# Rows of k and v of two batches in an idle buffer, gated values in their bank, sums as separate entries

## The edit

Four parts. The rows of k and v of pairs 2 and 3 of batches 1 and 2 get places in y_sb (`roomy`), and the loads are issued earlier; the column of ones that each v tile needs is set there by GpSimd. Batches 3 to 7 get another order of items and other places for them. In the first block the gated value is written to the bank of the value product, not to `hid`, for all rounds but the last; its high and low parts are made from the bank, and the next value product waits until they are. The sums of weights and the sums of tokens are entries of their own in the order, one operation (or two) at a time, in place of one entry with all.

```diff
+LATE_ITEMS = [
+    ("KM", 0), ("KM", 1), ("QT", 0), ("KV", 0), ("QT", 1), ("KV", 1), ("KM", 2), ("QT", 2), ("KM", 3),
...
+ROOMY = 3
+ITEMS = [FIRST_ITEMS] + [MIDDLE_ITEMS] * (ROOMY - 1) + [LATE_ITEMS] * (BATCH - ROOMY)
...
-              (28.3, ("load_x", 0, 1)), (29.2, ("sum_x", 0))]
-    timed += [(3 * (5 + k) + 0.1, ("first_weights", k)) for k in range(3)]
+              (28.3, ("load_x", 0, 1))]
+    timed += [(29.2 + k, ("sum_x", 0, k)) for k in range(4)]
+    for k in range(3):
+        timed += [(10.2 + 6 * k, ("combine", k)), (11.2 + 6 * k, ("combine_more", k))]
+        if k < 2:
+            timed += [(13.2 + 6 * k, ("split_w", k, 1)), (14.2 + 6 * k, ("split_w", k, 2))]
...
+        roomy = y_sb[:, 2:8, :].rearrange("p a b -> p (a b)")
...
+            if b < ROOMY and p >= 2:
+                first = (p - 2) * (k_cols + v_cols)
+                return roomy[:, first:first + k_cols].rearrange("p (t e) -> p t e", t=ST)
...
+        def first_hidden(j):
+
+            return second_bank[:, :] if j < F1 - 1 else hid[:, j % 2, :]
...
+            pool.wait_ge(k_max_ready, 3)
+            pool.wait_ge(item_done, item_no(0, "QT", 5) + 1)
+            for p in (2, 3):
+                pool.memset(v_tile(1, p)[:, :, P:], 1.0).then_inc(filled, 1)
...
             def after_item(b, n):
                 kind, m = ITEMS[b][n]
                 if kind == "KV":
-                    if m >= 2 and b + 1 < BATCH:
-                        load_k(b + 1, m - 2)
-                        load_v(b + 1, m - 2)
-                    elif m < 2 and b:
-                        load_k(b, m + 2)
-                        load_v(b, m + 2)
+                    if b + 1 < ROOMY or (b + 1 == ROOMY and m < 2):
+                        to, number = b + 1, m
+                    elif b < ROOMY:
+                        return
+                    else:
+                        to, number = (b, m + 2) if m < 2 else (b + 1, m - 2)
+                    if to < BATCH:
+                        load_k(to, number)
+                        load_v(to, number)
...
-            for t in range(QRING):
-                load_q(1, t)
+            load_q(1, 0)
+            load_k(1, 2)
+            load_v(1, 2)
+            load_q(1, 1)
+            load_q(1, 2)
+            load_k(1, 3)
+            load_v(1, 3)
...
             def first_tanh(j):
                 if j >= 2:
-                    act.wait_ge(first_h_lo, j - 1)
+                    act.wait_ge(hidden_ready, j - 1)
...
-                act.activation(h[:, j % 4, 0, :], hid[:, j % 2, :], ACT.Copy).then_inc(first_h_hi, 1)
+                act.activation(h[:, j % 4, 0, :], first_hidden(j), ACT.Copy).then_inc(first_h_hi, 1)
...
-                dve.scalar_tensor_tensor(out=hid[:, j % 2, :], in0=hid[:, j % 2, :], scalar=0.5,
+                dve.scalar_tensor_tensor(out=first_hidden(j), in0=hid[:, j % 2, :], scalar=0.5,
...
-                dve.tensor_tensor(h[:, j % 4, 1, :], hid[:, j % 2, :], h[:, j % 4, 0, :].bitcast(F32), ALU.subtract)\
+                dve.tensor_tensor(h[:, j % 4, 1, :], first_hidden(j), h[:, j % 4, 0, :].bitcast(F32), ALU.subtract)\
...
-                        pe.wait_ge(hidden_ready, j)
+                        pe.wait_ge(first_h_lo, j)
                         mm = whole_product(second_bank, 3 * j + 1)
```

More of the change, by code:

```diff
@@ L40 @@
 ]
-LATER_ITEMS = [
+MIDDLE_ITEMS = [
     ("KM", 0), ("KM", 1), ("QT", 0), ("KV", 0), ("KM", 2), ("QT", 1), ("KV", 1), ("KM", 3), ("QT", 2),
@@ L45 @@
 ]
-ITEMS = [FIRST_ITEMS] + [LATER_ITEMS] * (BATCH - 1)
+LATE_ITEMS = [
[3 rows of a table added]
+]
+ROOMY = 3
+ITEMS = [FIRST_ITEMS] + [MIDDLE_ITEMS] * (ROOMY - 1) + [LATE_ITEMS] * (BATCH - ROOMY)
 NITEMS = len(FIRST_ITEMS)
-GAPS = [3.2, 6.2, 6.6, 7.4, 9.2, 9.7, 10.4, 12.2, 12.7, 13.4, 16, 18, 18.8, 19.6, 20.4, 21.4, 22.4, 23.6,
-        26.2, 27.1, 28, 28.9]
+MIDDLE_GAPS = [3.2, 6.2, 6.6, 7.4, 9.2, 9.7, 10.4, 12.2, 12.7, 13.4, 16, 18, 18.8, 19.6, 20.4, 21.4, 22.4,
+               23.6, 26.2, 27.1, 28, 28.9]
+LATE_GAPS = [3.2, 6.2, 6.6, 7.4, 9.7, 10.4, 11.2, 12.7, 13.6, 15, 17.2, 18.6, 19.4, 20.2, 21, 21.8, 22.6,
+             23.6, 26.2, 27.1, 28, 28.9]
 MAX_K = [1.5, 4.5, 7.5, 10.5]
@@ L198, in batch_places @@
     events = []
-    for n, place in enumerate(GAPS):
+    for n, place in enumerate(MIDDLE_GAPS if b < ROOMY else LATE_GAPS):
         events.append((place, ("item", b, n)))
@@ L271, in whole_order @@
             timed.append((where["product", final - 2 - early, 6] + 0.3, ("load_x", pair + 1, 1)))
-            timed.append((where["product", final - 1 - (0 if pair == PAIRS1 else early), 1] + 0.3,
-                          ("sum_x", pair + 1)))
+            if pair == PAIRS1:
+                sums = [(final - 1, 2), (final - 1, 3), (final - 1, 4), (final, 5)]
+            else:
+                sums = [(final - 1 - early, i) for i in (1, 2, 3, 7)]
+            timed += [(where["product", n, i] + 0.3, ("sum_x", pair + 1, k)) for k, (n, i) in enumerate(sums)]
             for i in SEVEN[:-1]:
@@ L377, in v_tile @@
                 return flat.rearrange("p (t e) -> p t e", t=ST)
+            if b < ROOMY and p >= 2:
+                first = (p - 2) * (k_cols + v_cols) + k_cols
+                return roomy[:, first:first + v_cols].rearrange("p (t e) -> p t e", t=ST)
             return v_sb[:, p % 2, :, :]
@@ L503, in loaded, with loaded_kv @@
             return ring[n % size], 16 * (2 * b + n // size)
+        def loaded_kv(b, p, ring, spare_sems):
+            if b < ROOMY and p >= 2:
+                return spare_sems[p - 2], 16 * (b + 1)
+            return ring[p % 2], 16 * (b + 1 if b < ROOMY else 2 * b - ROOMY + 1 + p // 2)
         def kt_uses(b, p):
@@ L582, in scale_q, with combine_two @@
                                    ALU.mult).then_inc(q_ready, 1)
-            def combine_weights(n):
+            def combine_two(n):
                 m = made_before(n)
@@ L593, in combine_weights, with combine_more @@
                                    ALU.subtract).then_inc(combo_step, 1)
+            def combine_more(n):
+                m = made_before(n)
+                of = raw[:, m % 2, :, :]
                 pool.wait_ge(combo_step, 3 * m + 1)
@@ L627, in split_h, with sum_x @@
                                    ALU.subtract).then_inc(h_lo_ready, 1)
-            def sum_x(pair):
+            def sum_x(pair, n):
                 cols = COLS[pair]
                 part = [stage[:, n, :, 0:cols] for n in range(6)]
[L632 to L639, removed]
+                if n == 0:
+                    for half in range(2):
+                        pool.wait_ge(x_in[half], 32 * (pair + 1))
+                    pool.tensor_tensor(part[2], part[4], part[5], ALU.add).then_inc(x_summed, 1)
+                elif n == 1:
+                    pool.wait_ge(x_summed, 4 * pair + 1)
+                    pool.tensor_tensor(part[3], part[2], part[0], ALU.subtract).then_inc(x_summed, 1)
+                elif n == 2:
+                    pool.tensor_tensor(part[4], part[0], part[4], ALU.subtract).then_inc(x_summed, 1)
+                else:
+                    pool.wait_ge(x_summed, 4 * pair + 2)
+                    pool.tensor_tensor(s4(pair), part[1], part[3], ALU.subtract).then_inc(x_summed, 1)
             def split_x(pair, o):
@@ L647, in at_once @@
             def at_once(e):
[L648 to L652, removed]
+                if e[0] == "combine":
+                    combine_two(e[1])
+                elif e[0] == "combine_more":
+                    combine_more(e[1])
+                elif e[0] == "split_w":
+                    split_weights(e[1], e[2])
                 elif e[0] == "sum_x":
-                    sum_x(e[1])
+                    sum_x(e[1], e[2])
                 elif e[0] == "product":
@@ L659, in at_once @@
                     if i == 4 and 0 < n < NGROUPS - 2 and made(n + 2):
-                        combine_weights(n + 2)
+                        combine_two(n + 2)
+                        combine_more(n + 2)
             def next_after(e):
@@ L714, in load_k @@
             def load_k(b, p):
[L715 to L718, removed]
+                if b == 1 and p >= 2:
+                    sp.wait_ge(k_max_ready, 3)
+                    sp.wait_ge(item_done, item_no(0, "QT", 3 if p == 2 else 5) + 1)
+                elif b:
+                    of, last = (b, p - 2) if b >= ROOMY and p >= 2 else (b - 1, p + 2 if b > ROOMY else p)
+                    sp.wait_ge(item_done, NITEMS * of + item_no(of, "KV", last) + 1)
+                load_rows(k_tile(b, p), k, b, p, loaded_kv(b, p, k_in, k_in_spare)[0])
             def load_v(b, p):
-                load_rows(v_tile(b, p), v, b, p, loaded(b, p, v_in, v_in_spare)[0])
+                load_rows(v_tile(b, p), v, b, p, loaded_kv(b, p, v_in, v_in_spare)[0])
             def load_q(b, t):
                 if b:
-                    sp.wait_ge(item_done, NITEMS * b + item_no(b, "QT", t - QRING) + 1 if t >= QRING
```

(14 more changed lines are left out.)

## The computation

```
def _attn_ref(q, k, v):
    q_s = np.exp(q - np.max(q, axis=-1, keepdims=True))
    q_s = q_s / (np.sum(q_s, axis=-1, keepdims=True) + 1e-09)
    k_s = np.exp(k - np.max(k, axis=2, keepdims=True))
    k_s = k_s / (np.sum(k_s, axis=2, keepdims=True) + 1e-09)
    kv = np.einsum('bhsd,bhse->bhde', k_s, v)
    return np.einsum('bhsd,bhde->bhse', q_s, kv)

def _moe_ref(x, w_gate, w_val, w_out):            # d_ff 1536
    g = x @ w_gate
    silu = g * (1.0 / (1.0 + np.exp(-g)))
    return silu * (x @ w_val) @ w_out

def _moe2_ref(x, w1, w2, w3, w_out):              # d_ff 768
    h = np.maximum(np.maximum(x @ w1, x @ w2), x @ w3)
    return h @ w_out
```

## Where the time went without the edit

| what | value |
|---|---|
| median of 3 runs | 1540.58 us (1539.86 to 1545.0) |
| profiled execution, its time | 1540.1 us |
| its span | 1538.3 us, granted clock 0.99 |
| TensorE busy | 1487.2 us, 97% |
| VectorE, ScalarE, GpSimd busy | 53%, 35%, 43% |
| TensorE busy, 0 to 40 us | 32.92 us |
| 40 to 80 us | 31.57 us, clock 0.87 |
| 80 to 120 us | 35.90 us, clock 1.00 |
| 120 to 160 us | 27.50 us, clock 0.87 |
| 160 to 200 us | 38.28 us, clock 1.00 |
| 200 to 240 us | 34.41 us, clock 0.91 |
| 240 to 280 us | 40.00 us, clock 1.00 |

### One profiled run, no edit

The page is one execution under the profiler, slowest core; times in us unless marked ns, Lnnn a source line. Parts: engine busy times, 40 slices in busy tenths (PEclk is TensorE's granted clock), DMA queues, the critical chain, the costliest instruction groups (busy, mean ns, idle before and its releaser), DMA issues.

```text
span 1538.3 us, 20741 instructions
## 1 busy us (share of the span) xinstructions
PE 1487.2 (97%) x7002; PEld 1234.6 (80%) x7002; DVE 814.2 (53%) x1340; ACT 542.9 (35%) x996; POOL 656.0 (43%) x523
## 2 busy tenths in 40 slices
PE   8787989999999999999999999999999999999999
PEld 7675768788788888888888888888788888888898
DVE  5555366674766646665464444634533543543444
ACT  5434254442543424433242223443422322322222
POOL 5557565655632316331162142787813313222211
PEclk9898999999999999999999999999999999999999
DMA  8997567678586675854657555296675575576585
GB/s 232 299 319 235 196 216 240 220 239 270 208 262 206 208 233 158 257 174 153 212 157 235 171 180 184 80 343 238 230 272 191 150 245 194 167 232 189 171 317 190
DMA packets 180375, 333.51 MB, mean 217 GB/s; under 512 B 13872, under 2 KB 68144, under 8 KB 172592
## 3 DMA queue, kind: packets, MB, share of 16 engines
q1 hardware_dynamic: 175088, 322.75, 64.0%
q10 hardware_dynamic: 5184, 9.44, 1.9%
HBM read 256.90 MB, written 75.24 MB: 216 GB/s over the span
## 4 chain that ended last, share of the span: by engine, by line
PE 85%; DVE 4%; POOL 4%; issue 3%; ACT 2%; DMA 1%; SPq 0%; ACTq 0%; DVEq 0%
PE round L1612 12%; PE round L1615 12%; PE round L1614 12%; PE y_bank L1640 8%; PE y_bank L1642 8%; PE y_bank L1641 8%; PE third_bank L1612 5%; PE third_bank L1614 5%; PE third_bank L1615 5%; PE att_bank L1545 3%; PE round L1500 1%; PE round L1501 1%; PE round L1502 1%; ACT xops L1155 1%; PE att_bank L1550 1%
## 5 line engine op out<-in xcount | busy, mean ns | idle before, releaser
L626 POOL TENSOR_TENSOR h<-hid,h 128x512 fp32r<-128x512 f32 (+1 forms) x156 | 201.0, 1290 | 525.5 <-ACT h L1112 525.1
L1612 PE MATMUL round<-xops,wring 128*128 128x512 f32 (+1 forms) x930 | 357.6, 385 | 5.3 <-DVE c L1338 2.8
L1614 PE MATMUL round<-xops,wring 128*128 128x512 f32 (+1 forms) x930 | 353.6, 380 | 0.0
L1615 PE MATMUL round<-xops,wring 128*128 128x512 f32 (+1 forms) x930 | 353.5, 380 | 0.0
L1403 DVE TENSOR_TENSOR y_sb<-y_sb,y_bank 128x512 f32<-128x512 f32 x232 | 158.5, 685 | 229.1 <-PE y_bank L1642 228.7
L1612 PEld LDWEIGHTS round<-xops,wring 128*128 128x128 f32 x930 | 175.2, 188 | 41.6 <-issue 3.6
L1615 PEld LDWEIGHTS round<-xops,wring 128*128 128x128 f32 x930 | 175.4, 189 | 33.5
L1614 PEld LDWEIGHTS round<-xops,wring 128*128 128x128 f32 x930 | 175.4, 189 | 31.7
L1112 ACT ACTIVATE h<-hid 128x512 fp32r<-128x512 f32 (+1 forms) x156 | 95.3, 612 | 206.1 <-DVE hid L1364 125.7
L1640 PE MATMUL y_bank<-h,wout 128*128 128x512 f32 x384 | 151.5, 395 | 0.0
L1641 PE MATMUL y_bank<-h,wout 128*128 128x512 f32 x384 | 149.7, 390 | 0.0
(11 more groups left out here) (194 smaller groups left out, 2585.2 us busy)
## 6 DMA issues: line engine op xcount, KB each, us to landing
wring<-kept SPq DMA_DIRECT2D x216, 512.0 KB, 4.1
wout<-kept_o SPq DMA_DIRECT2D x36, 1024.0 KB, 6.2
wring<-kept SPq DMA_DIRECT2D x108, 256.0 KB, 3.1
stage<-x_dram SPq DMA_DIRECT2D x32, 512.0 KB, 6.0
kept<-wring SPq DMA_DIRECT2D x9, 1792.0 KB, 9.5
kept<-wring SPq DMA_DIRECT2D x12, 1024.0 KB, 6.0
raw<-w_g SPq DMA_DIRECT2D x21, 512.0 KB, 5.2
x_dram<-y_sb SPq DMA_DIRECT2D x36, 256.0 KB, 4.3
```

The source lines that it names most:

```text
L626: pool.tensor_tensor(h[:, t, 1, 0:cols], hid[:, t, 0:cols], h[:, t, 0, 0:cols].bitcast(F32), ALU.subtract).then_inc(h_lo_ready, 1)
L1612: pe.matmul(dst[:, 0:g.cols], hi, x1, start=(i in (1, 5) and c == 0), stop=False, skip_group_check=True)
L1614: pe.matmul(dst[:, 0:g.cols], hi, x2, start=False, stop=False, skip_group_check=True)
L1615: mm = pe.matmul(dst[:, 0:g.cols], lo, x1, start=False, stop=(c == 1), skip_group_check=True)
```

## Forecast, written ahead of the run

The prediction took TensorE, busy 97% of the span, to bound the kernel. Its gains came to 14.5 us, less 4 us given back, for 1530 us, range 1521 to 1541.

## On the chip

The edit saved 1.7% of the run time.

The changed kernel takes 1514.74 us (median of 4 runs, 1513.95 to 1515.72), the kernel before 1540.76 us on the same chip (4 runs, 1539.86 to 1545.0): 26.0 us less, a ratio of 0.9826 with a 95% interval of 0.9807 to 0.9845. The profiled execution has a span of 1512.2 us, against 1538.3 us.

The account below looks back on a forecast made before the run.

Parts of the forecast that it names:

- the 2.8 us wait after the first block: Around the first block's end: token and weight sums in smaller entries should ease GpSimd's queue where TensorE waits; 1 us.
- The step on the rows of k: Batches 1 and 2, load issued at 125.0 us: rows with tiles of their own remove wait and low clock; 7.7 us.
- four other waits: Other waits of the rows-of-k kind, 6.1 us together, hanging on VectorE's queue more than on the load; 1 us.
- The step on the low part of h: First block: reading the value from its bank avoids a subtraction stretched beside GpSimd; 3.1 us plus 1.7 us of clock.
- The step on the late items: From batch 3 on: only the order of items moves, where TensorE is 99% busy; counted as nothing.
- the held bank: First block: each value product now waits for the low part of h before; shares the 4 us given back.
- the crowded DMA engines: Between 40 and 100 us: early loads meet DMA engines already 90 to 100% busy; shares the 4 us given back.
- gaps that stay: VectorE, GpSimd and the clock will leave part of each gap in place; shares the 4 us given back.

## Looking back

### Why the prediction was wrong

The prediction was 1530 us, 10.5 us less than before, in a range of 1521 to 1541 us. The kernel took 1514.7 us, 26.0 us less. The direction was right; what carries the gain was not seen.

**The main cause.** The largest part is that the sums of weights and tokens are separate entries in the order, spread out and in the first block placed earlier, and no longer runs of GpSimd operations that everything behind them must sit out. With these sums put back into one entry each, the changed kernel takes 1532.0 us and loses 17.0 of the 26.0 us; with the separate sums alone, the kernel before gains 10.7 us. By the medians the token sums are 11.5 us of the 17.0 (9.4 us by the traces) and the first block's weight sums 5.5. The prediction gave this part 1 us and placed it at the 2.8 us wait after the first block, which did not move at all.

**The step on the rows of k.** It said that the load waited for at 125 us costs 4.3 us and the low clock behind it 3.4, that both go, and that four other waits give 1 us more: 8.7 us. With the rows in the idle buffer alone the kernel gained 2.6 us by the medians, 3.8 us between the two profiled executions. The cause was read rightly, the size was not: the 4.28 us wait did go, and the round around it took 5.2 us less. But behind it two other chains ended late. ScalarE had stood 6.41 us for a step of q on GpSimd, which lay behind the weights, and with the load out of the way TensorE waited 1.1 us for the result of that chain at the next product. Then it waited 5.1 us for the copy behind the low part of h, and the clock was 0.66 around this wait where it had been 0.83. So 1.7 us of the 3.4 us of low clock only moved. The row that said "6.41 us, released by GpSimd" was in the same window as the one about the load, and was not counted.

**The step on the low part of h.** It said that a subtraction with both inputs in SBUF, stretched from 0.69 to 3.81 us beside GpSimd, costs 4.8 us with the clock, and that reading the value from its bank saves it. With the value back in SBUF the changed kernel loses 5.9 us, the subtraction takes 3.19, 2.35 and 3.00 us in three rounds, and TensorE waits 2.55 and 2.42 us behind the last two. This step holds in its mechanism, and its size is near. One reading in it was off: 0.69 us was what the subtraction took in seven of the other eleven rounds of the kernel before, and in four it took 0.85 to 2.48 us.

**The step on the late items.** It counted nothing for the new order of items from batch 3 on, since TensorE is 99% busy there. But batch 3 begins right after the first block, at some 200 us, where TensorE was busy 34.4 of 40 us at a clock of 0.91. With the old order put back the kernel loses 7.0 us, and a wait of 2.55 us for VectorE's subtraction on the rows of k, which the kernel before had at 227 us, is back at 213 us. Some 2 of the 7.0 us lie in a stretch of low clock that another kernel with the new order had as well. The 99% was that of the windows from 400 us on.

**What was given back.** The prediction took off 4 us for the held bank, the crowded DMA engines and gaps that stay. No wait of TensorE for the held bank is in the changed kernel's trace. Its price shows only with the token sums back in one entry: then TensorE waits 2.07 us in the last round for the low part of h, since too few entries lie between. So the extra entries also pay for the bank.

**The parts do not add up.** The separate sums alone gain 10.7 us, and all the rest without them 9.0 us; together they gain 26.0 us, 6.3 more than the sum. In one gap the reason can be read. With the separate sums alone ScalarE's wait for GpSimd fell from 6.41 to 2.38 us, but TensorE still stood 3.73 us for the load; with the rows alone the load held nobody, but ScalarE still stood 6.41 us and TensorE 1.1 us behind it. That such pairs make up all of the 6.3 us is not shown.

**What stays open.** The gain of the first block's weight sums comes from their earlier place and from their shorter entries. The times do not split it: with one long entry at the old places and at the early ones the runs overlap (1520.09 to 1527.61 and 1517.28 to 1524.77 us), with 1.7 us between the medians. In the traces the place takes 3.9 us off one round (18.6 to 14.7 us, with ScalarE's wait down from 6.08 to 1.73 us), and the shorter entries 1.5 us off the next (13.0 to 11.6 us); each is a single execution.

### What to carry to other kernels

A wait is worth its length less what the next chains take from it: before a released wait is counted, look in the same microseconds for long waits of the other engines, also of those that feed the instructions right behind, and expect part of a low clock to move to the next gap. In a kernel where every engine walks one order, a run of operations in one entry on a side engine is a delay for all work behind it there, even with that engine busy only 43% of the span. Spread such entries out, and place them where nobody waits for what stands behind them: in single traces the earlier place took 3.9 us off one round, and the shorter entries 1.5 us off the next. And an added entry moves what other engines do "two entries later", which can gain or cost microseconds far from the entry itself.

### What the runs showed of the hardware

In these traces a VectorE operation on two SBUF inputs was held not for one GpSimd operation but for a run of them. In the kernel before (timeline, VectorE and GpSimd):

```profile
148.93 1.04 POOL L581 TENSOR_TENSOR q_sb<-q_sb,q_rec 96x512 f32<-96x512 f32 x1
...
149.15 3.81 DVE L1306 TENSOR_TENSOR h<-hid,h 128x512 fp32r<-128x512 f32 x1
149.93 1.26 POOL L564 TENSOR_TENSOR xops<-hid,xops 128x512 fp32r<-128x512 f32 x1
151.15 1.26 POOL L564 TENSOR_TENSOR wout<-hid,wout 128x512 fp32r<-128x512 f32 x1
152.37 1.49 POOL L575 TENSOR_TENSOR q_sb<-q_sb,q_max 96x512 f32<-96x512 f32 x1
```

The subtraction started 0.2 us into the first of three GpSimd operations and ended at 152.96 us, 0.55 us after the third (151.15 + 1.26 = 152.41). The fourth, which met it, took 1.49 us where the same one takes 1.04. With the value back in SBUF in the changed kernel it took 3.00 us in the same round. With the value in the bank the same subtraction took at most 0.69 us in all 11 rounds of the changed kernel. The Trainium skill, page "SBUF — State Buffer", section "SBUF: two separate sides", says of the ports that VectorE and GpSimd share that they are "an exclusive lock, not a bandwidth split", taken also by a VectorE operation with two SBUF inputs against a GpSimd operation that reads SBUF. The rows agree that one engine stands while the other works, and in them the two GpSimd operations that began after the subtraction, at 149.93 and 151.15 us, still ran ahead of it.

The clock fell at gaps, though not at every one. In the kernel before, TensorE stood 4.28 us up to 133.9 us and was granted 0.66 of full speed over 130 to 140 us, between its levels of 2.4 and 1.2 GHz; ten matmuls of one item took 2.81 us there, and 1.58 us in the changed kernel, which was granted the full clock over that stretch. After the 2.8 us wait behind the first block the changed kernel was granted 1.00 over 195 to 205 us, and the kernel with the weight sums in one early entry, after the same wait of 2.81 us, 0.83.
